# Choosing between two accumulator banks by estimated release time, and emptying the first half of the attention-value product ahead of the transposed tile's copies

## The edit

`give_banks` no longer takes the bank closed longest ago. It keeps an estimate, in slots, of when each bank comes free: the slot in which its job ends plus a constant by kind of job and by part of the slot (early, late). A new job takes the bank with the smaller estimate among those with no open job. In ScalarE's and VectorE's streams the special place of the `pv` job with t = 2 is dropped: it is handled with the other jobs that end in the early part, ahead of `act_pt_hi` and `act_exp`, and ahead of `dve_pt_lo`.

```diff
     def give_banks():
-        pieces = [piece for s in plan for part in plan[s] for piece in part]
-        pieces += [(job, 0, STEPS[job[0]]) for job in TAIL]
-        given, used, order, open_jobs = {}, [0, 0], [0, 1], {}
-        for job, first, end in pieces:
+        given, used, free_at, open_jobs = {}, [0, 0], [0.0, 0.0], {}
+        free_after = {"pv": (0.7, 0.7), "a": (0.45, 1.0), "u": (0.45, 1.0), "b": (0.8, 1.35), "w3t": (0.9, 1.4), "w34": (0.9, 1.4)}
+        pieces = [(s, part, piece) for s in plan for part in range(2) for piece in plan[s][part]]
+        pieces += [(LAST + 1 + n, 1, (job, 0, STEPS[job[0]])) for n, job in enumerate(TAIL)]
+        for s, part, (job, first, end) in pieces:
             if first == 0:
-                bank = next(n for n in order if n not in open_jobs.values())
+                bank = min((n for n in range(2) if n not in open_jobs.values()), key=lambda n: free_at[n])
                 used[bank] += 1
                 given[job] = (bank, used[bank])
                 open_jobs[job] = bank
             if end == STEPS[job[0]]:
-                bank = open_jobs.pop(job)
-                order.remove(bank)
-                order.append(bank)
+                free_at[open_jobs.pop(job)] = s + free_after[job[0]][part]
         return given
...
         for s in plan:                      # act_attention
             h, t = divmod(s, NT)
-            late_pv = [job for job in ended(s, 0) if job[0] == "pv" and t == 2]
             for job in ended(s, 0):
-                if job not in late_pv:
-                    act_job(act, job)
+                act_job(act, job)
             if tile_there(s - 2):
                 act_pt_hi(act, s - 2)
             if tile_there(s + 1):
                 act_exp(act, s + 1)
-            for job in late_pv:
-                act_job(act, job)
...
                 dve_inverse(dve, s)         # dve_attention
-            late_pv = [job for job in ended(s, 0) if job[0] == "pv" and t == 2]
             for job in ended(s, 0):
-                if job not in late_pv:
-                    dve_job(dve, job)
+                dve_job(dve, job)
             if tile_there(s - 2):
                 dve_pt_lo(dve, s - 2)
-            for job in late_pv:
-                dve_job(dve, job)
```

## What the kernel has to compute

```python
scores = scale * np.matmul(q, k.transpose(0, 1, 3, 2))
thresh = np.max(scores, axis=-1, keepdims=True) - tau
scores = np.where(scores >= thresh, scores, -1000000000.0)
attn = np.exp(scores - np.max(scores, axis=-1, keepdims=True))
attn = attn / (np.sum(attn, axis=-1, keepdims=True) + 1e-09)
x = np.matmul(attn, v)                      # 32 heads -> (2304, 512)

h = (x @ w1) * (x @ w2) @ w3 @ w_out        # 512 -> 1024 -> 1024 -> 512
h = h @ w_in                                # 512 -> 2048
out = (h * (1.0 / (1.0 + np.exp(-h)))) @ w_out2
```

## The kernel as it stood

| what | value |
|---|---|
| time, median of 3 | 1148.06 us |
| the profiled execution | 1149.84 us, span 1148.1 us |
| TensorE matmul busy | 1052.4 us, 92% |
| VectorE / ScalarE / GpSimd busy | 576.7 (50%) / 506.0 (44%) / 537.8 us (47%) |
| granted TensorE clock, mean | 0.984 of full speed |
| 250 to 430 us (attention with dense jobs) | TensorE busy 165.90 of 180.00 us, VectorE 131.96, ScalarE 103.54 |
| 430 to 610 us (the same) | TensorE busy 165.65 of 180.00 us, VectorE 132.21, ScalarE 102.15 |
| VectorE `pt_lo` (L811), all 160 | 630 ns mean; 67.4 us idle before them, 66.5 us of it until ScalarE's `pt_hi` |

### Its profile

The page is one execution under the profiler, slowest core; times in us unless marked ns, Lnnn a source line. Parts: engine busy times, 40 slices in busy tenths (PEclk is TensorE's granted clock), DMA queues, the critical chain, the costliest instruction groups (busy, mean ns, idle before and its releaser), DMA issues.

```text
span 1148.1 us, 21482 instructions
## 1 busy us (share of the span) xinstructions
PE 1052.4 (92%) x7360; PEld 990.2 (86%) x7360; DVE 576.7 (50%) x1508; ACT 506.0 (44%) x1223; POOL 537.8 (47%) x837
## 2 busy tenths in 40 slices
PE   2888877998998999899989999999999999999998
PEld 1778866998888988889988889989898898998997
DVE  3777777786776877667867431161121121121221
ACT  3565666565555655565655442232241241231320
POOL 4465577665565655556645421282241331332421
PEclk9999997999999999999999999999999999999999
DMA  8533333323232333223231030411001001001000
GB/s 233 135 81 79 82 84 69 69 50 83 43 66 62 61 66 64 53 64 70 53 69 28 16 153 21 159 47 37 11 27 37 9 27 37 9 27 37 0 19 19
DMA packets 126292, 67.68 MB, mean 59 GB/s; under 512 B 101376, under 2 KB 110080, under 8 KB 125696
## 3 DMA queue, kind: packets, MB, share of 16 engines
q1 hardware_dynamic: 126208, 66.61, 23.1%
HBM read 38.27 MB, written 9.44 MB: 42 GB/s over the span
## 4 chain that ended last, share of the span: by engine, by line
PE 78%; issue 7%; ACT 6%; DVE 4%; DMA 2%; POOL 1%; SPq 1%; ACTq 0%; DVEq 0%; POOLq 0%
PE sc_ps L986 16%; PE acc_ps L519 13%; PE acc_ps L534 9%; PE tr_ps L1003 9%; PE trem_ps L1003 9%; PE acc_ps L502 7%; PE tr_ps L486 5%; PE sc_ps L471 5%; PE acc_ps L558 3%; DMA q_st<-k_st 1%; PE trem_ps L488 1%; DVE x_f L823 1%; ACT pv_tmp L660 1%; DVE row_max L780 1%; ACT prob L625 1%
## 5 line engine op out<-in xcount | busy, mean ns | idle before, releaser
L902 POOL TENSOR_SCALAR prob<-prob,row_inv,p_add 128x576 f32<-128x576 f32 (+1 forms) x160 | 131.6, 822 | 200.4 <-DVE row_inv L806 200.0
L1059 POOL TENSOR_TENSOR g_lo<-gate,g_hi 128x256 fp32r<-128x256 f32 x144 | 107.5, 749 | 245.2 <-ACT g_hi L1028 245.1
L519 PE MATMUL acc_ps<-x_hi,w_hi 128*128 128x288 f32 x512 | 159.7, 312 | 12.8 <-DVE x_f L823 10.3
L1019 ACT ACTIVATE sig<-sc_ps 128x256 f32<-128x256 f32 x144 | 55.1, 383 | 256.9 <-PE sc_ps L986 256.9
L986 PE MATMUL sc_ps<-u_hi,wi_hi 128*128 128x256 f32 x576 | 162.1, 281 | 1.3 <-DVE gate L1037 1.3
L986 PE MATMUL sc_ps<-u_lo,wi_hi 128*128 128x256 f32 x576 | 161.7, 281 | 0.0
L986 PE MATMUL sc_ps<-u_hi,wi_lo 128*128 128x256 f32 x576 | 161.4, 280 | 0.0
L519 PE MATMUL acc_ps<-x_hi,w_lo 128*128 128x288 f32 x512 | 151.8, 296 | 0.0
L519 PE MATMUL acc_ps<-x_lo,w_hi 128*128 128x288 f32 x512 | 151.8, 296 | 0.0
L471 PE MATMUL sc_ps<-k_st,q_st 128*128 128x288 f32 x640 | 119.4, 311 | 30.3 <-DMA k_st<-k_st 18.3
L793 DVE SCALAR_TENSOR_TENSOR prob<-sc_ps,thr,prob 128x576 f32<-128x576 f32 (+1 forms) x160 | 129.0, 806 | 35.9 <-ACT prob L625 35.1
(11 more groups left out here) (95 smaller groups left out, 2555.6 us busy)
## 6 DMA issues: line engine op xcount, KB each, us to landing
q_st<-k_st SPq DMA_DIRECT2D x64, 144.0 KB, 2.3
k_st<-k_st SPq DMA_DIRECT2D x64, 144.0 KB, 2.5
qk_blk<-in_q_dram SPq DMA_DIRECT2D x64, 72.0 KB, 2.4
qk_blk<-in_k_dram SPq DMA_DIRECT2D x64, 72.0 KB, 2.5
u_dram<-u_sb SPq DMA_DIRECT2D x32, 144.0 KB, 1.8
u_raw<-u_dram SPq DMA_DIRECT2D x9, 512.0 KB, 3.7
out_dram<-o_sb SPq DMA_DIRECT2D x18, 256.0 KB, 2.0
v_raw<-in_v_dram SPq DMA_DIRECT2D x32, 128.0 KB, 2.4
```

The costliest lines, as they stand in the source:

```text
L519: last = nc.tensor.matmul(acc[:, 0:HALF], w[:, kt, m * P:(m + 1) * P], x[:, kt, cols], start=(kt == 0 and w is hi and x is x_hi), stop=(kt ...
L902: nc.gpsimd.tensor_scalar(p, p, row_inv[0:m, s % 2:s % 2 + 1], p_add[0:m, :], ALU.mult, ALU.add).then_inc(normed, 1)
L1059: nc.gpsimd.tensor_tensor(g_lo[:, m, :], gate[:, m % 2, :], g_hi[:, m, :].bitcast(F32), ALU.subtract).then_inc(g_lo_made, 1)
```

## On the chip

Run time went down by 2.9%.

The kernel after the change takes 1114.82 us (median of 4 runs, 1114.4 to 1118.9) against 1149.03 us before (median of 4, 1147.28 to 1152.0). The ratio is 0.9708, its 95% interval 0.9676 to 0.9739: 34 us, or 2.9%, faster.

What follows compares the result with a forecast made beforehand. TensorE was taken to set the pace while attention and dense jobs run together, losing mostly to accumulator-bank waits. Nearly 36 us of waits, less about a fifth, gave a gain of 29 us: 1119 us, range 1108 to 1135 us.

Steps and rivals of the forecast that it cites:

- the waits belong to the first half: TensorE's 28 waits on the add emptying the product with v, 36.1 us, all come from the first half's late emptying.
- the early copy delays nothing: The first half's 0.40 us copy fits in ScalarE's 2.15 us of idle time and delays the transposed tile's copy by nothing.
- the choice of banks is worth no term: Choosing banks by estimate only shifts single jobs, so the forecast gives it no gain or cost.
- The rival price of 45 us: New choice makes jobs take still-busy banks, about 0.7 us per product half: 45 us, ending near 1157 us; chance of slower 0.05.
- the deduction of a fifth: About a fifth off the 36 us for waits coming up behind (mask, low part, other bank), leaving a gain of 29 us.

## Afterwards

### Why the prediction was right

The prediction was 1119 us, a gain of 29 us; the kernel takes 1114.82 us, a gain of 34 us.

**The cause.** The kernel became faster because VectorE and ScalarE now empty the bank of the product's first half as soon as TensorE has filled it. With that order alone, and the old choice of banks, the kernel took 1111.23 us against 1147.69 us before. What was late was not the work but its place in line: the copy (0.40 us) and the add (0.45 us) stood behind the transposed tile's copy, an exponential of 0.74 us and a subtraction, while ScalarE sat idle for 2.15 us, and the bank was released 3.00 us after the half's last matmul. Now it is 0.93 us in the trace.

**That the release was the cause, and not VectorE's lighter queue.** In one kernel ScalarE alone emptied the bank, 0.84 us after the last matmul, and VectorE's add kept its late place: it took 1119.93 us, against 1147.69 us before. With ScalarE's copy early but the add late, the bank was released 2.44 us after the last matmul and the kernel took 1126.46 us. The first of these gains, 28 us, came with no wait of TensorE on this bank's release, the second, 21 us, with 19.9 us of such waits left. What VectorE gains by having no add just before its mask was not measured by itself: the order alone is 9 us faster than the first of these two kernels, and that also holds what the second copy costs. An engine's queue works in order here: in the kernel with the late add, the finished copy lay unused for 1.55 us (406.59 to 408.14) while VectorE first idled and then did its subtraction. The Trainium skill says the same (PSUM — Partial Sum Buffer, "Engine vs sequencer instructions"): the queues of ScalarE, VectorE and GpSimd are strictly first in, first out.

**That the waits belong to the first half.** The prediction put all 36.1 us of the 28 waits on the add down to the first half, because there was nearly one for each head. Right: once that half alone was handled earlier, no wait on the add was left in the trace. It was 38.3 us that went, with one more wait of 2.2 us that the prediction did not count.

**That the early copy delays nothing.** Right. ScalarE still waits 0.21 us for the transposes behind its copy, and VectorE 0.34 us for the tile's high part behind its add. The copy takes 394 ns in the median of the trace after. An estimate from the Trainium skill (VectorE: DVE Perf Modes, "The TRN2 errata — SBUF-src ops pay a fixed extra latency per instruction", 172 cycles and one for each element for ScalarE reading PSUM) is (172 + 288) / 1.2 GHz = 383 ns, which the trace bears out within 3%.

**That the choice of banks is worth no term.** Right. It gives 12 of 256 jobs another predecessor, all among the first 8 heads, and alone it took 1149.33 us against 1147.69 us (ratio interval 0.9999 to 1.0038). The rival price of 45 us for it was never near.

**What was mis-sized: the deduction of a fifth.** The prediction took 7 us off 36 us for waits that would come up behind, and forecast a gain of 29 us; it was 34 us. A wait did come up, and larger than that: 10.7 us, where the second half takes the bank of a `b` job whose multiplication stands behind VectorE's mask. In one of those heads the first half's bank came free 2 us earlier, but the second half started only 0.8 us earlier (4.28 us after the end of the first half before the change, 3.46 us after it). What was missing is on the other side: the kernel's gain is not waits alone. In the traces the span fell by 35.0 us, of which TensorE's idle time is 24.3 us and its busy time, with the same matmuls, 10.7 us. The prediction had no term for busy time; that the forecast came within 5 us owes something to these two misses, which stand against each other.

In the stage from the first `a` product to the last scores, the traces show 442.8 us before and 413.5 us after, 29.3 us less. TensorE's waits on banks there fell by 32.0 - 9.5 - 0.5 = 22.0 us, and its busy time by 407.9 - 400.6 = 7.3 us. Of the 7.3 us, about 4 us are clock. These are stretches of the kernel before (us; busy us with instructions of TensorE matmul, weight load, VectorE, ScalarE, GpSimd; granted clock; DMA share; GB/s):
```profile
500.00:502.00 2.00, 2.00 (x18) 2.00 (x17) 1.08 (x4) 0.00 (x0) 0.82 (x2) 1.00 0.89 162
502.00:504.00 2.00, 0.50 (x4) 0.26 (x3) 0.69 (x1) 1.76 (x4) 0.98 (x3) 1.00 0.72 136
504.00:506.00 2.00, 1.39 (x6) 1.39 (x7) 1.28 (x3) 0.46 (x2) 0.00 (x0) 0.64 0.25 82
506.00:508.00 2.00, 2.00 (x10) 2.00 (x10) 0.58 (x1) 0.00 (x0) 0.00 (x0) 0.50 0.00 0
508.00:510.00 2.00, 2.00 (x18) 2.00 (x17) 0.94 (x5) 0.91 (x3) 1.24 (x3) 1.00 0.00 0
```
TensorE was idle from 502.49 to 504.61, all of it a wait for the add (2.11 us), and then ran at 0.50, the 1.2 GHz level, until it came back to 2.4 GHz before 508. Ten matmuls in 2 us stand there where 18 are usual. The same happened after the wait of 2.11 us near 346 (clock 0.50 from 348 to 350), and at 198 to 202, behind waits on the mask and on `pt_lo`. After the change every stretch of 2 us between 190 and 628 us has a granted clock of 1.00; over two long stretches:
```profile
250.00:430.00 180.00, 173.60 (x1321) 168.38 (x1320) 139.75 (x391) 109.21 (x263) 108.75 (x191) 1.00 0.33 68
430.00:610.00 180.00, 172.31 (x1309) 166.85 (x1308) 139.19 (x390) 107.61 (x260) 111.83 (x196) 1.00 0.27 57
```
The 4 us are an estimate, the sum of (1 - granted clock) times the length over the stretches of 2 us: 0.6 us after 199.7, 1.7 us from 346 to 352 and 1.7 us from 504 to 508. A part of the last 3.3 us is the restart: the first matmul after a stop takes 0.40 us in the rows instead of 0.29 us, and the stage has 20 waits on banks instead of 32, by which 12 x 0.11 = 1.3 us would go (an estimate). The other 2 us stay unassigned. The Trainium skill describes such a gate (TensorE: Matmul & The Clock Gate, "What's actually happening"): the clock passes at half rate or in full by how busy TensorE has lately been. The traces agree as to the two levels, 0.50 behind these stops and 1.00 elsewhere in the stage (a stretch in which it changes shows a value between); not every stop was followed by it.

**Whether the choice of banks costs something in the new order.** The order alone was measured at 1111.23 us and the whole change at 1114.82 us, but not side by side, and the trace of the whole change loses more clock before 190 us: 15.4 us against 10.2 us from 10 to 190 us, summed in the same way over stretches of 10 us, which is as much as the 5.3 us by which its first `a` product starts later (194.5 and 189.2 us). From there to the last scores the two take 413.5 and 413.3 us. No cost of the choice of banks is shown, but a small one is not excluded: with the old order of work the interval of the ratio reaches 1.0038, which is 4 us.

### What to carry to other kernels

When TensorE waits for an accumulator, look at what stands ahead of its emptying in the emptying engines' queues, before adding buffers: an evacuation of 0.4 us placed behind an instruction that waits for TensorE can hold the bank for 3 us. If two engines empty a bank in turn, both must be moved; one of them gave 21 of 36 us here. And size such a gain by the waits minus those of the next bank in line (10.7 us here): that next bank, and not the one released early, may set when TensorE goes on. The gain can still be more than the waits, where some stops were followed by a lower clock (about 4 us here).

### What the runs showed of the hardware that was not expected

In the kernel before, a stop of 2.11 us was twice followed by about 3 us of TensorE at 1.2 GHz. It does not follow every stop. The 14 waits on the add ahead of the dense products `a`, `b` and `u` there are these two and twelve of 1.71 or 1.72 us, and behind none of the twelve did the clock fall: at the one near 443 us TensorE was busy for 0.45 of 2 us and the clock stayed at 1.00. Nor does the length alone tell the two kinds apart. The kernel with the new choice of banks alone has the same two long waits, of 2.12 us each; behind the one at 346 to 348 us, with TensorE busy for 0.00 of 2 us, the clock stayed at 1.00, and behind the one at 502 to 504 us it fell to 0.50. What tells them apart was not found.

Where two runs of one kernel lie far apart, the clock differs with them. The kernel with the new choice of banks alone took 1147.15 us at a mean granted clock of 0.987 and 1156.44 us at 0.978; the order alone took 1109.52 us at 0.991 and 1115.01 us at 0.985. Differences of 3 us between two such kernels want the clock beside them before they are given to the code.
